# Summing the squares of a prefix product with TensorE identity products, and a new order of the pieces around it

### Which function is being tuned?

```python
mag = np.sqrt(a_re * a_re + a_im * a_im)
scale = np.minimum(mag, 0.999) / (mag + 1e-06)
a_re_n, a_im_n = (a_re * scale, a_im * scale)
for t in range(S):
    new_re = ar * S_re - ai * S_im
    new_im = ar * S_im + ai * S_re
    kv = np.einsum('bhd,bhe->bhde', k[:, :, t], v[:, :, t])
    S_re, S_im = (new_re + kv, new_im)
    y[:, :, t] = np.einsum('bhd,bhde->bhe', q[:, :, t], S_re)
```

### Which lines change?

The sum of the two squares is taken from VectorE. Per piece TensorE adds the two halves with two products by the identity into PSUM, in three parts of 384 columns that alternate between banks 4 and 5; ScalarE reads each part twice, once with the logarithm (into one half of the temporary, with the floor as a bias) and once with a copy (into the other half). The turns of q and k use banks 0 to 3 instead of 0 to 5. VectorE's order changes: the last piece of q is scaled after the second piece of k, not before. ScalarE's order changes: the estimate of piece 0 comes before the copies of q's piece 0, and those of pieces 2 and 3 before the copies of the same piece of q. On TensorE each sum stands ahead of the turns of the same piece of q. Besides, some semaphores of loads are merged (not shown), and `floor_bias` is a column of 128 x 1.

```diff
         kk = region(9216, C, D)
         QH = region(13824, C, 2, D)
         qq = region(23040, C, D)
-        TMP = region(27648, 2, 2, PW)
+        TMP = [region(at, 2, PW) for at in (27648, 27648 + 2 * PW) * 2]
+        SW = PW // 3
         QT = region(32256, P, C, parts=R)
         MAG = region(27648, NPC, 3, PW)
 
...
 
         SC_BANK = (1, 2, 7)
         LATE = 2
+        NTURN, SUM_BANK = 4, (4, 5)
 
 
         PIECE_DONE = [2 * (JB - 1) + 2 * ((p + 1) * NB // NPC - 1) for p in range(NPC)]
...
                 if p >= 2:
                     act.wait_ge(s["k_scaled"], p - 1)
                 for half in range(2):
-                    act.activation(steps(TMP[:, p % 2, half]), part(half, p), ACT.Square)\
+                    act.activation(steps(TMP[p][:, half]), part(half, p), ACT.Square)\
                        .then_inc(s["inv_squares"], 1)
 
             def inv_log(p):
-                act.wait_ge(s["inv_summed"], p + 1)
-                act.activation(TMP[:, p % 2, 1], TMP[:, p % 2, 0], ACT.Ln, scale=2.0 ** LIFT)\
-                   .then_inc(s["log_done"], 1)
+                for h in range(3):
+                    cols = slice(h * SW, (h + 1) * SW)
+                    act.wait_ge(s["inv_summed"], 3 * p + h + 1)
+                    for to, fn, factor, extra in ((1, ACT.Ln, 2.0 ** LIFT, {"bias": floor_bias[:, 0:1]}), (0, ACT.Copy, 1.0, {})):
+                        act.activation(TMP[p][:, to, cols], bank[SUM_BANK[(3 * p + h) % 2]][:, 0:SW], fn, scale=factor, **extra)\
+                           .then_inc(s["sum_evac"], 1)
 
             def inv_estimate(p):
 
-                act.wait_ge(s["log_done"], NPC + p + 1)
-                act.activation(TMP[:, p % 2, 1], TMP[:, p % 2, 1], ACT.Exp, scale=-1.0,
+                act.wait_ge(s["sum_evac"], 6 * (p + 1))
+                act.activation(TMP[p][:, 1], TMP[p][:, 1], ACT.Exp, scale=-1.0,
                                bias=lift_bias[:, 0:1]).then_inc(s["inv_ready"], 1)
 
             def evac_turned(dst, g, turned, evac, slot):
                 act.wait_ge(turned, g + 1)
                 act.activation(dst[:, :, g * TG:(g + 1) * TG],
-                               bank[slot % 6][0:R, :].rearrange("p (i n) -> p n i", i=TG),
+                               bank[slot % NTURN][0:R, :].rearrange("p (i n) -> p n i", i=TG),
                                ACT.Copy).then_inc(evac, 1)
 
             def q_piece(p):
...
             act.wait_ge(s["a_scaled"], NPC)
             inv_squares(0)
             inv_squares(1)
+            inv_log(0)
+            inv_estimate(0)
             q_piece(0)
-            for p in range(2):
-                inv_log(p)
-                inv_estimate(p)
+            inv_log(1)
+            inv_estimate(1)
             q_piece(1)
             inv_squares(2)
-            q_piece(2)
             inv_log(2)
             inv_estimate(2)
-            q_piece(3)
+            q_piece(2)
 
             def k_piece(p):
                 for g in range(p * NG // NPC, min((p + 1) * NG // NPC, NG - LATE)):
                     evac_turned(KTt, g, s["k_turned"], s["k_evac"], NG + g)
 
             inv_squares(3)
-            k_piece(0)
             inv_log(3)
             inv_estimate(3)
+            q_piece(3)
+            k_piece(0)
             for p in range(1, NPC):
                 k_piece(p)
 
...
                 dve.tensor_tensor(part(A, p), RAW[:, :, p * PS:(p + 1) * PS, :].rearrange("p r i d -> p i r d"),
                                   both(steps(u)), ALU.mult).then_inc(s["a_scaled"], 1)
 
+            link(dve.memset(floor_bias[:], FLOOR * 2.0 ** LIFT))
             for p in range(NPC - 1):
                 norm2(p)
             scale_a(0)
...
                 multiply(by_block[:, :, j + 1:j + 2].rearrange("p n j r d -> p (n j) r d"),
                          by_block[:, :, j:j + 1].rearrange("p n j r d -> p (n j) r d"), NB, j,
                          0, 2 * NB * D)
-            def inv_sum(p):
-                dve.wait_ge(s["inv_squares"], 2 * p + 2)
-                dve.scalar_tensor_tensor(out=TMP[:, p % 2, 0], in0=TMP[:, p % 2, 0], scalar=FLOOR,
-                                         in1=TMP[:, p % 2, 1], op0=ALU.add, op1=ALU.add)\
-                   .then_inc(s["inv_summed"], 1)
-
             def scale_q(p):
 
                 dve.wait_ge(q_loaded[p], 16)
...
                    .then_inc(s["q_scaled"], 1)
 
             def sharpen(p):
-                u, w = TMP[:, p % 2, 0], TMP[:, p % 2, 1]
+                u, w = TMP[p][:, 0], TMP[p][:, 1]
                 dve.wait_ge(s["inv_ready"], p + 1)
-                refine(w, u, u, 0.0)
+                refine(w, u, u, FLOOR)
 
             def scale_k(p, halves=1):
-                w = steps(TMP[:, p % 2, 1])
+                w = steps(TMP[p][:, 1])
                 dve.wait_ge(k_loaded[p], 16)
                 link(dve.tensor_tensor(w, w, part(kk, p), ALU.mult))
                 dve.wait_ge(s["q_scaled"], p + 1)
...
 
             finish_piece(0)
             finish_piece(1)
-            inv_sum(0)
             scale_q(0)
             finish_piece(2)
-            inv_sum(1)
             scale_q(1)
             finish_piece(3)
             sharpen(0)
             scale_k(0)
             scale_q(2)
-            inv_sum(2)
-            scale_q(3)
 
             dve.tensor_copy(a_end[:], A[:, C - 1]).then_inc(s["ends_ready"], 1)
             ends = A[:, C - 1]
...
 
             sharpen(1)
             scale_k(1)
+            scale_q(3)
             sharpen(2)
-            inv_sum(3)
             scale_k(2)
             dve.wait_ge(s["min_turned"], 1)
             link(dve.tensor_reduce(least[0:1, 0:1], bank[7][0:1, 0:P], AX, ALU.min))
...
 
 
             def turn(src_b, g, turned, slot, evac):
-                if slot >= 6:
+                if slot >= NTURN:
                     pe.wait_ge(evac[0], evac[1])
                 for j in range(TG):
-                    last = pe.transpose(bank[slot % 6][0:R, j * P:(j + 1) * P],
+                    last = pe.transpose(bank[slot % NTURN][0:R, j * P:(j + 1) * P],
                                         src_b[:, g * TG + j].rearrange("p r d -> p (r d)"), ident[:])
                 last.then_inc(turned, 1)
 
...
             for b in range(B):
                 pe.matmul(bank[5 + b][:, 0:H // 2 * C], ident[:], zeros[:, 0:H // 2 * C], start=True, stop=True)
 
+            def sum_squares(p):
+
+                pe.wait_ge(s["inv_squares"], 2 * p + 2)
+                for h in range(3):
+                    n = 3 * p + h
+                    if n >= 2:
+                        pe.wait_ge(s["sum_evac"], 2 * n - 2)
+                    to = bank[SUM_BANK[n % 2]][:, 0:SW]
+                    for half in range(2):
+                        last = pe.matmul(to, ident[:], TMP[p][:, half, h * SW:(h + 1) * SW],
+                                         start=(half == 0), stop=(half == 1))
+                    last.then_inc(s["inv_summed"], 1)
+
             for g in range(NG):
                 if g == 0:
                     pe.wait_ge(s["v_ready"], 2)
                 if g % (NG // NPC) == 0:
+                    sum_squares(g // (NG // NPC))
                     pe.wait_ge(s["q_scaled"], g // (NG // NPC) + 1)
-                turn(QH, g, s["q_turned"], g, (s["q_evac"], g - 5))
+                turn(QH, g, s["q_turned"], g, (s["q_evac"], g - NTURN + 1))
             pe.wait_ge(s["min_ready"], 1)
             pe.transpose(bank[7][0:1, 0:P], end_min[:], ident[:]).then_inc(s["min_turned"], 1)
             for g in range(NG):
...
                 elif g % (NG // NPC) == 0:
                     pe.wait_ge(s["k_scaled"], g // (NG // NPC) + 1)
                 n = NG + g
-                turn(A, g, s["k_turned"], n, (s["q_evac"], n - 5) if n - 5 <= NG else (s["k_evac"], n - 5 - NG))
+                freed = n - NTURN + 1
+                turn(A, g, s["k_turned"], n, (s["q_evac"], freed) if freed <= NG else (s["k_evac"], freed - NG))
 
 
             KTc = KTt.rearrange("r (n c) i -> r n c i", c=NC)
```

More of the change, by code:

```diff
@@ L219, in gated_scan_moe_glu_kernel @@
         tiny_bias, lift_bias = sb("tiny_bias", [P, 1]), sb("lift_bias", [P, 1])
+        floor_bias = sb("floor_bias", [P, 1])
         early = sb("early", [P, 1])
@@ L273, in gated_scan_moe_glu_kernel @@
         bank = [ctx.enter_context(nc.psum_tensor(f"bank{i}", [P, 512], fp32)) for i in range(8)]
-        names = """consts_ready y_cleared v_loaded wb_loaded v_turned v_evac v_scored v_ready wgate_loaded squares_ready norm2_ready mag_ready log_done mag_inverse vec_chain
-            inv_summed inv_ready
+        names = """consts_ready y_cleared v_loaded v_turned v_evac v_scored v_ready small_loaded squares_ready norm2_ready mag_ready log_done mag_inverse vec_chain
+            inv_summed sum_evac inv_ready
             a_scaled prefix_prod prefix_done q_scaled k_half k_scaled inv_squares q_turned q_evac k_turned k_evac k_evac_late
@@ L283, in gated_scan_moe_glu_kernel @@
```

(17 more changed lines are left out.)

### What does the profiler show before the change?

One profiled execution on the slowest core, in us unless ns is written; L12 is line 12 of the kernel. 1 busy time (PEld: TensorE's weight loads), 2 busy tenths in 40 slices (PEclk: granted clock), 3 DMA queues, 4 the chain that ended last, 5 costly groups with the idle time before them and its releaser, 6 DMA issues.

```text
span 611.9 us, 9986 instructions
## 1 busy us (share of the span) xinstructions
PE 509.9 (83%) x3890; PEld 496.3 (81%) x3890; DVE 391.6 (64%) x715; ACT 265.6 (43%) x520; POOL 64.0 (10%) x77
## 2 busy tenths in 40 slices
PE   0029804176999967999999999999999999999998
PEld 0029704165899955999999999999999999999997
DVE  4999999997688757898878877553134213512321
ACT  4942225287233334676666665652036113502220
POOL 2000000001000004114721020402100010010000
PEclk9999956677999997999999999999999999999999
DMA  8990000032977436788898765301100000000001
GB/s 319 350 220 3 1 0 1 19 129 117 266 154 151 105 85 191 238 289 255 222 317 263 237 226 172 89 0 40 40 2 0 14 27 0 1 27 13 1 2 39
DMA packets 63291, 70.71 MB, mean 116 GB/s; under 512 B 34976, under 2 KB 52768, under 8 KB 62736
## 3 DMA queue, kind: packets, MB, share of 16 engines
q1 hardware_dynamic: 57392, 59.87, 33.4%
q0 software_dynamic: 2880, 7.30, 3.9%
q10 hardware_dynamic: 2976, 2.96, 1.4%
HBM read 55.89 MB, written 14.22 MB: 115 GB/s over the span
## 4 chain that ended last, share of the span: by engine, by line
PE 71%; DVE 1%; DMA 1%; issue 1%; ACT 0%; DVEq 0%; POOLq 0%
PE bank L1640 35%; PE bank L1730 12%; PE bank L1684 11%; PE bank L1481 4%; PE bank L1551 2%; PE bank L1526 2%; PE bank L1554 2%; PE bank L1507 1%; PE bank L1649 1%; PE bank L1535 1%; DMA arena<-x_scratch,src_i 1%; PE bank L1659 1%; PE bank L1589 1%; PE bank L1473 0%; ACT arena L691 0%
## 5 line engine op out<-in xcount | busy, mean ns | idle before, releaser
L1388 DVE TENSOR_TENSOR HF<-arena,bank 128x384 f32<-128x384 f32 x48 | 26.6, 554 | 91.1 <-PE bank L1640 86.7
L1640 PE MATMUL bank<-XNT,WG 128*128 128x384 f32 x432 | 82.9, 335 | 0.0
L1640 PE MATMUL bank<-XNT,WV 128*128 128x384 f32 x432 | 82.6, 334 | 0.0
L844 ACT ACTIVATE arena<-bank 128x384 f32<-128x384 f32 x48 | 23.6, 492 | 134.7 <-PE bank L1640 134.6
L1640 PEld LDWEIGHTS bank<-XNT,WV 128*128 128x128 f32 x432 | 75.6, 188 | 0.0
L1730 PE MATMUL bank<-WO,HT 128*128 128x384 f32 x432 | 75.5, 334 | 0.0
L1640 PEld LDWEIGHTS bank<-XNT,WG 128*128 128x128 f32 x432 | 75.4, 188 | 0.0
L1730 PEld LDWEIGHTS bank<-WO,HT 128*128 128x128 f32 x432 | 74.9, 188 | 0.0
L1412 PE MATMUL bank<-ident,arena 128*96 128x128 f32 x192 | 33.1, 352 | 46.9 <-DVE arena L948 39.1
L1412 PEld LDWEIGHTS bank<-ident,arena 128*96 128x96 f32 x192 | 29.5, 167 | 51.4 <-issue 22.7
L1684 PE MATMUL bank<-W,HT 128*128 128x384 f32 (+1 forms) x384 | 69.2, 339 | 0.0
(11 more groups left out here) (184 smaller groups left out, 811.4 us busy)
## 6 DMA issues: line engine op xcount, KB each, us to landing
S<-in_moe_w_dram SPq DMA_DIRECT2D x32, 768.0 KB, 6.8
kh_scratch<-arena SPq DMA_DIRECT2D x4, 1152.0 KB, 4.2
arena<-kh_scratch SPq DMA_DIRECT2D x6, 576.0 KB, 6.0
arena<-decay_scratch SPq DMA_DIRECT2D x14, 192.0 KB, 5.7
arena<-in_a_re_dram SPq DMA_DIRECT2D x4, 576.0 KB, 7.4
arena<-in_a_im_dram SPq DMA_DIRECT2D x4, 576.0 KB, 8.5
arena<-in_q_dram SPq DMA_DIRECT2D x4, 576.0 KB, 13.7
arena<-in_k_dram SPq DMA_DIRECT2D x4, 576.0 KB, 17.1
```

Source lines behind the costliest of these rows:

```text
L844: act.activation(SG[:, f % 2, :], bank[2 + f % 2][:, 0:TB], ACT.Silu)\
L1388: dve.tensor_tensor(HF[:, f % 2, :], SG[:, f % 2, :], bank[4 + f % 2][:, 0:TB], ALU.mult)\
L1640: last = pe.matmul(to, l, r, start=(n == 0), stop=(n == len(steps) - 1))
```

### What were the times without the change?

| quantity | value |
|---|---|
| time, median of 3 runs | 614.12 us (613.91 to 615.18) |
| profiled execution, time | 613.61 us |
| profiled execution, span | 611.9 us |
| PE busy | 509.9 us (83%) |
| PEld busy | 496.3 us (81%) |
| DVE busy | 391.6 us (64%) |
| ACT busy | 265.6 us (43%) |
| POOL busy | 64.0 us (10%) |
| DVE busy, 80 to 110 us | 29.3 of 30 us |
| PE busy, 80 to 110 us | 9.9 of 30 us |
| granted TensorE clock, 80-90, 90-100, 100-110, 110-130, 130-150 us | 0.50, 0.57, 0.66, 0.57, 0.91 |

### What did the forecast say?

VectorE was taken to bound the kernel from 80 to 155 us. Removing four sums saves 5.1 us, but a new wait at the last piece gives most back; a 1.5 us loss was expected: 615.6 us, range 611.6 to 619.5.

### What happened to the run time?

The kernel now needs 0.98% more time.

The changed kernel takes 620.61 us (median of 4 runs, 620.16 to 621.42), the kernel before 614.05 us beside it. The ratio is 1.0098, with a 95% interval of 1.0078 to 1.0119: slower by 6.6 us. The profiled execution has a span of 619.7 us against 611.9.

What follows compares the result with a forecast made beforehand.

Steps and rivals of the forecast that it cites:

- three outcomes: For the whole kernel: faster 0.29, same 0.23, slower 0.48.
- the sum itself: The forecast's balance in the scan: 5.1 us saved on VectorE, most given back through new waits, a 1.5 us loss expected.
- the four sums taken from VectorE: In the scan, each sum was priced at 1.27 us from start to start, 5.1 us together, as the whole gain.
- reach the minimum: VectorE, without its sums, reads the flag's minimum at about 137 us; before, it was read at 142.26 us.
- The estimate of piece 2: In the scan, TensorE's three parts, then logarithm, copy and exponential, end at 129 to 131 us.
- that of piece 3: The estimate after piece 2's six copies and the squares of piece 3, ending at 140 to 144 us.
- The last sharpening: VectorE's step after the minimum's turn and reduction, to start at 144 to 147 us, against 144.35 before.
- ScalarE's copies: 22 copies of k and six of q before the scores, about 14 us at 0.5 each, ending at 155 or 158.
- A small loss of 1.5 us: The expected net effect on the kernel, with most of the 5.1 us given back.
- One price: Two 384-column products on TensorE: 2.9 us at the slow clock, estimated 1.45 us at twice that clock.
- VectorE's wait for the minimum: New wait expected at the last piece: the minimum's turn follows q's last piece, which follows the sum of piece 3.
- The way to be faster: TensorE at full clock from 120 us, wait for the minimum 3 us, about 2 us gained: 612.1 us; faster 0.29.

### Why was the prediction wrong?

The forecast was 615.6 us, at most 619.5, with slower as the likeliest of three outcomes; the kernel takes 620.61, slower by 6.6 us. The direction was right, the size was not.

**The main cause is a wait of TensorE behind a branch 80 us after the change, switched on by the position of its code.** The new products lengthened TensorE's program by 99 instructions. Behind them it takes a branch over 360 instructions, and from the flag of this branch to the next product it now took 5.35 us instead of 1.2. With 150 idle instructions put ahead, the changed kernel had the 1.2 us back and took 616.91 us, 1.0019 of the time before instead of 1.0098; the kernel before, lengthened by 100 idle instructions and otherwise untouched, got a wait of 5.4 us and ran at 1.0038. So it is the code's position, and it costs about 2 to 5 us of the 6.6 (0.38% as added to the kernel before, 0.79% as taken from the changed one). The two figures do not meet: the changed kernel as built was timed in an earlier session, in which the kernel before took 614.05 us and not 615.66. In the two profiled executions, 7.8 us apart, 4.2 us lie in this wait, 2.3 in the later start of the scores and 1.3 in a wait for the decays behind them.

What TensorE waits for there is inferred. A 16 KB packet of an instruction queue starts some 3 us behind the flag in all six profiled kernels; in the two with the long wait TensorE's product starts 1.4 to 1.5 us after the packet's end, in the four others it had started before the packet. The Trainium skill's page "Runtime: NRT & Kernel Launch", section "Instruction fetch mechanics", says that a taken branch whose target is not in the fetched window of two 16 KiB pages waits for a DMA of that page; the traces agree with it, with 4.2 us between the long wait and the short one.

**The step that failed** is the sum itself: it ran from the four sums taken from VectorE to the start of the scores, and took for granted that all behind it would only shift. No term stood for what the added instructions do elsewhere, so the upper end of the range held the scan alone. In place of nothing this term measured 4.2 us in the trace.

**The scan was forecast nearly as it came.** VectorE, rid of its sums, was to reach the minimum at about 137 us, and reached it at 137.6. The estimate of piece 2 was to end at 129 to 131 us and ended at 129.7, that of piece 3 at 140 to 144 and ended at 143.4. The last sharpening was to start at 144 to 147 us and started at 146.77; ScalarE's copies were to end at 155 or 158 and ended at 157.0. A small loss of 1.5 us was forecast for all this; with the code shifted the changed kernel takes 0.19% more than the kernel before, 1.2 us. One price was right by luck: two products by the identity took 2.9 us in the row that the forecast used, and were read as products at the slow clock, but the trace has a granted clock of 1.00 in that stretch (70 to 76 us). In the changed kernel such a pair took 2.93 us at 0.50 (from 92.30 us on) and 1.36 us at 1.00 (a third of the 4.07 us from 99.25 on), the two values that the forecast assumed.

**Which wait binds was half right.** The forecast put VectorE's wait for the minimum first, and ScalarE's tail of copies beside it. With the code shifted, turning the minimum earlier moved VectorE's last sharpening by 3.0 us and the time not at all (1.0022 against 1.0019): the 28 copies behind piece 3's estimate, 13.7 us without a gap, set the start of the scores. In the changed kernel as built the wait for the minimum did bind a little later: its last piece of k was stored late, the load of the decays was issued late, and VectorE stood 1.26 us for them.

**The way to be faster was named; with it the kernel comes out level, or 1 us better.** The forecast gave 612.1 us, 2 us of gain, if TensorE had its full clock from 120 us on and VectorE's wait for the minimum shrank to 3 us. As built, TensorE idles 3.4 us while ScalarE squares piece 3, and the sum of this piece takes 6.4 us at a granted clock of 0.64 (0.50 in its first 4.2 us). With idle products in this gap, and the code shifted, it took 4.2 us at 1.00, the wait for the minimum was 5.2 us, not 7.6, and the kernel took 0.9984 of the time before (0.9969 to 0.9998). That is less than the kernel before varies by itself, and the scores began no earlier than in its profile (155.46 against 155.41 us). The sum of piece 2 stayed slow (6.3 us), so the forecast's whole condition was not tried. The Trainium skill's page "TensorE: Matmul & The Clock Gate", Part 1, gives the two levels, 1.2 GHz when idle and 2.4 GHz when busy; the granted clocks of 0.50 and 1.00 agree with it.

**Left open.** The wait for the decays was 1.26 us in the changed kernel's profiled execution, 0.43 us in the one with idle products, and did not occur in the two others with shifted code. What decides it was not tried. Nor is it known why the kernel before took 1.6 us more in the second session.

### What carries over to other kernels?

A change that adds instructions to an engine moves all code behind it: look at each taken branch of that engine after the change, at the time from the flag to the first instruction behind it, before blaming the changed stage. Work moved to an idle TensorE may run at the half clock if it waits for its input in a gap, as the sums of pieces 2 and 3 did here; if it lies on a chain of small steps, the price is to be taken at that clock. Time saved on the busiest engine is worth what the next chain allows: here ScalarE's copies, which all waited for the last estimate.

### What did the runs show of the hardware that was not expected?

- 100 to 150 instructions that do nothing, at a place where the engine idles, changed the kernel's time in both directions: 0.38% more in the kernel before, 0.79% less in the changed one. In the traces they switched a wait of 4.2 us behind one branch, 200 us later, on or off.
- The wait behind this taken branch was 1.2 us in four profiled kernels and 5.35 and 5.4 us in two, with nothing between. A 16 KB instruction packet starts some 3 us behind the flag in all six; only in the two does TensorE start its product after it.
- A sum of six products of 384 columns (12 records) took 4.1 to 4.2 us at a granted clock of 1.00, and 6.3 to 7.1 us after TensorE had idled for 3.3 to 13.9 us, where the clock was 0.50 at first.
